# Attention pieces ahead of the up product and raw loads by head in a gated-attention and two-layer feed-forward kernel

**Profile.** One profiled execution on the slowest core, in us unless ns is written; L12 is line 12 of the kernel. 1 busy time (PEld: TensorE's weight loads), 2 busy tenths in 40 slices (PEclk: granted clock), 3 DMA queues, 4 the chain that ended last, 5 costly groups with the idle time before them and its releaser, 6 DMA issues.

```text
span 1089.8 us, 24095 instructions
## 1 busy us (share of the span) xinstructions
PE 956.1 (88%) x9864; PEld 928.1 (85%) x9864; DVE 601.0 (55%) x1176; ACT 435.7 (40%) x849; POOL 252.8 (23%) x296
## 2 busy tenths in 40 slices
PE   0034688899899899998999999999999999999998
PEld 0034587898898888988989999999999999999998
DVE  6637569478486694885864447533333333333332
ACT  2001335444544445444445555433333333333333
POOL 4433342143242322432320124300101010101000
PEclk9999889899999999999999999999999999999999
DMA  8562761821733527327333304100000000000000
GB/s 188 135 139 58 164 122 29 182 52 54 164 64 104 102 52 169 67 64 152 64 91 64 83 27 127 36 1 23 1 22 23 1 23 1 22 1 23 1 22 22
DMA packets 164909, 74.61 MB, mean 68 GB/s; under 512 B 132864, under 2 KB 150976, under 8 KB 164800
## 3 DMA queue, kind: packets, MB, share of 16 engines
q1 hardware_dynamic: 154576, 57.15, 23.1%
q10 hardware_dynamic: 10224, 15.93, 6.4%
HBM read 51.12 MB, written 20.74 MB: 66 GB/s over the span
## 4 chain that ended last, share of the span: by engine, by line
PE 56%; issue 15%; DVE 12%; POOL 6%; DMA 3%; ACT 3%; ACTq 3%; SPq 2%; POOLq 0%; DVEq 0%
PE acc_ps L512 9%; PE acc_ps L514 9%; PE acc_ps L513 9%; PE h_ps L512 9%; PE h_ps L514 9%; PE h_ps L513 9%; DVE prod L745 4%; ACTq L238 3%; DVE St L806 2%; POOL x_mid L929 2%; DVE h_ps L867 1%; DVE sS L749 1%; ACT g L661 1%; POOL ba L935 1%; PE at_ps L404 1%
## 5 line engine op out<-in xcount | busy, mean ns | idle before, releaser
L867 DVE SCALAR_TENSOR_TENSOR h_ps<-g,h_ps 128x384 f32<-128x384 f32 x256 | 143.7, 561 | 310.1 <-ACT g L666 179.1
L574 ACT ACTIVATE g_hi<-h_ps 128x384 fp32r<-128x384 f32 x256 | 125.8, 491 | 183.4 <-DVE h_ps L867 183.4
L512 PE MATMUL acc_ps<-g_hi,wb_hi 128*128 128x384 f32 x384 | 140.4, 366 | 14.5 <-ACT x_mid L574 10.0
L666 ACT ACTIVATE g<-h_ps,half_bias 128x384 f32<-128x384 f32 x128 | 74.5, 582 | 170.2 <-PE h_ps L514 170.1
L661 ACT ACTIVATE g<-h_ps,half_bias 128x384 f32<-128x384 f32 x128 | 74.6, 583 | 156.8 <-PE h_ps L514 139.7
L512 PE MATMUL h_ps<-x_hi,wa_hi 128*128 128x384 f32 x384 | 131.4, 342 | 2.2 <-DVE wa_lo L826 2.2
L514 PE MATMUL acc_ps<-g_hi,wb_lo 128*128 128x384 f32 x384 | 131.2, 342 | 0.0
L513 PE MATMUL acc_ps<-g_lo,wb_hi 128*128 128x384 f32 x384 | 131.1, 342 | 0.0
L514 PE MATMUL h_ps<-x_hi,wa_lo 128*128 128x384 f32 x384 | 131.0, 341 | 0.0
L513 PE MATMUL h_ps<-x_lo,wa_hi 128*128 128x384 f32 x384 | 130.9, 341 | 0.0
L514 PE MATMUL acc_ps<-wa_hi,g_lo 128*128 128x384 f32 x384 | 128.3, 334 | 0.0
(11 more groups left out here) (125 smaller groups left out, 1716.5 us busy)
## 6 DMA issues: line engine op xcount, KB each, us to landing
pT<-d_p SPq DMA_DIRECT2D x32, 168.0 KB, 3.0
x_mid<-in_q ACTq DMA_DIRECT2D x32, 144.0 KB, 4.4
d_k<-x_mid SPq DMA_DIRECT2D x16, 288.0 KB, 2.7
d_e<-prod SPq DMA_DIRECT2D x16, 288.0 KB, 2.5
d_q<-x_mid SPq DMA_DIRECT2D x16, 288.0 KB, 3.4
kS<-d_e SPq DMA_DIRECT2D x64, 72.0 KB, 2.6
tm<-d_q SPq DMA_DIRECT2D x64, 72.0 KB, 2.6
tm<-d_k SPq DMA_DIRECT2D x64, 72.0 KB, 2.6
```

The costliest lines, as they stand in the source:

```text
L512: nc.tensor.matmul(out_ap, hi_l, hi_r, start=start, stop=False, skip_group_check=True)
L574: return nc.scalar.activation(dst, src, ACT.Copy, **kw)
L666: nc.scalar.activation(g[:, s % 2, :], h_ps[:, s % HBANKS, 0:U], ACT.Relu, bias=half_bias[:, 1:2], scale=1.0).then_inc(s_sq, 1)
L867: nc.vector.scalar_tensor_tensor(full, g[:, s % 2, :], ops[0], full, ops[1], ops[2]).then_inc(s_g, 1)
```

**Starting point.**

| | before |
|---|---|
| time, median of 3 runs | 1096.35 us (1090.06 to 1097.07) |
| profiled execution's own time | 1091.71 us |
| its span | 1089.8 us |
| TensorE matmul, busy | 956.1 us (88%) |
| VectorE, busy | 601.0 us (55%) |
| ScalarE, busy | 435.7 us (40%) |
| GpSimd, busy | 252.8 us (23%) |

**Computes.**

```python
for t in range(S):
    state = alpha[:, :, t, :, None] * state + einsum('bhd,bhe->bhde', k[:, :, t], v[:, :, t])
    y[:, :, t] = einsum('bhd,bhde->bhe', q[:, :, t], state)
x = y.transpose(0, 2, 1, 3).reshape(B * S, H * D)          # 3072 x 384
h = x @ w_in;  g = where(h >= 1, h, where(h <= -1, 0, (h + 1)**2 / 4));  x = g @ w_out
h = x @ w_in2; out = (h * clip(h + 3, 0, 6) / 6) @ w_out2
```

**Patch.** The inner products of a pair and the additions of the next move ahead of the up product of their step, and the states ahead of the join of theirs; ScalarE writes attention's outputs ahead of the gate. Raw loads become one transfer for each head of the pairs (two a tensor, where there were four, one for each pair), in steps 12, 13 and 14. Of VectorE's rows 9 and 10, both in step 8, row 10 moves to step 9. SyncE writes q back ahead of the keys weighted for the end (e).

```diff
@@ -46,7 +46,7 @@
 
 def block_slots():
 
-    return {1: (0, 1), 2: (2,), 4: (3,), 5: (4, 5), 6: (6, 7), 7: (8,), 8: (9, 10), 10: (11,)}
+    return {1: (0, 1), 2: (2,), 4: (3,), 5: (4, 5), 6: (6, 7), 7: (8,), 8: (9,), 9: (10,), 10: (11,)}
 
 
 def place(s):
@@ -337,11 +337,11 @@
                     load_tm(n + 3)
                 if unit_ok(b):
                     n = PAIRS * b
-                    write_k(b)
-                    write_e(b)
-                    write_q(b)
                     if b:
                         load_v(n)
+                    write_k(b)
+                    write_q(b)
+                    write_e(b)
                     load_kS(n)
                     load_tm(n)
                     write_S(b)
@@ -488,6 +488,16 @@
                         additions(k + 1)
                     intra(k)
 
+            def between_pairs(a, s):
+                k, part = place(s)
+                n = PAIRS * a + k
+                if unit_ok(a) and part == 2:
+                    intra(n)
+                    if k + 1 < PAIRS:
+                        additions(n + 1)
+                if unit_ok(a) and s == 0:
+                    additions(n)
+
             def attention(u, s):
                 a, b = u + 1, u + 2
                 k, part = place(s)
@@ -495,16 +505,10 @@
                 if a == 0:
                     opening(s)
                 elif unit_ok(a):
-                    if s == 0:
-                        additions(n)
                     if part == 0:
                         to_dims(n)
                     if part == 1:
                         products(n)
-                    if part == 2:
-                        intra(n)
-                        if k + 1 < PAIRS:
-                            additions(n + 1)
                 if unit_ok(b) and s == 13:
                     block_decays(b)
 
@@ -558,8 +562,12 @@
                 if (u, s) == (0, 0):
                     for i in range(LAG):
                         up(i)
+                if u >= 0 and (u, s) != (0, 0):
+                    between_pairs(u + 1, s)
                 if u >= 0:
                     up(u * FS + s + LAG)
+                if (u, s) == (0, 0):
+                    between_pairs(u + 1, s)
                 attention(u, s)
                 if u >= 0:
                     down(u * FS + s)
@@ -578,20 +586,26 @@
                     src = v[0, 2 * ORDER[n] + h, 0:U, :]
                     act.dma_start(vv[r0:r1, n], src.rearrange("(c t) d -> t c d", t=CHUNK)).then_inc(s_v[n], 16)
 
-            def next_raw(b, s):
-
-                if s == 13:
-                    act.wait_ge(s_qt, 3 * b)
-                    act.wait_ge(s_kh, 5 * b)
-                    act.wait_ge(s_dpad, b)
-                    raw(act, ba, alpha, b, s_ra)
-                if s == 14:
-                    act.wait_ge(s_qo, 32 * b)
-                    raw(act, bq, q, b, s_rq)
-                if s == 15:
-                    act.wait_ge(s_ko, 32 * b)
-                    act.wait_ge(s_kend, b)
-                    raw(act, bk, k, b, s_rk)
+            def next_raw(t, dram, b, signal):
+                for h in range(2):
+                    src = dram[b // HALVES].rearrange("(p h) (z b r) d -> h z p b (r d)", h=2, z=HALVES, r=ROWS)[
+                        h, b % HALVES]
+                    act.dma_start(t[:, h].rearrange("p r d -> p (r d)"), src).then_inc(signal, 16)
+
+            def next_alpha(b):
+                act.wait_ge(s_qt, 3 * b)
+                act.wait_ge(s_kh, 5 * b)
+                act.wait_ge(s_dpad, b)
+                next_raw(ba, alpha, b, s_ra)
+
+            def next_q(b):
+                act.wait_ge(s_qo, 32 * b)
+                next_raw(bq, q, b, s_rq)
+
+            def next_k(b):
+                act.wait_ge(s_ko, 32 * b)
+                act.wait_ge(s_kend, b)
+                next_raw(bk, k, b, s_rk)
 
             def w_high(j):
                 hi, _, src = group_parts(j)
@@ -704,15 +718,22 @@
                         gate(i)
                         g_high(i)
                 if u >= 0:
+                    outputs(u + 1, s)
                     gate(u * FS + s + LAG)
                 if (u, s) in W_SPLIT:
                     w_high(W_SPLIT[u, s])
                 attention(u, s)
                 if u >= 0:
                     g_high(u * FS + s + LAG)
-                outputs(u + 1, s)
-                if unit_ok(u + 3) and s in (13, 14, 15):
-                    next_raw(u + 3, s)
+                if u < 0:
+                    outputs(u + 1, s)
+                if unit_ok(u + 3):
+                    if s == 12:
+                        next_alpha(u + 3)
+                    if s == 13:
+                        next_q(u + 3)
+                    if s == 14:
+                        next_k(u + 3)
                 if u >= 0 and s == FS - 1:
                     finish(u)
             for s in range(L2, LAST):
@@ -726,8 +747,8 @@
         def _(dve):
             def row(b, i):
                 if i == 0:
-                    dve.wait_ge(s_rq, 64 * (b + 1))
-                    dve.wait_ge(s_rk, 64 * (b + 1))
+                    dve.wait_ge(s_rq, 64 + 32 * b)
+                    dve.wait_ge(s_rk, 64 + 32 * b)
                     if b:
                         dve.wait_ge(s_eo, 32 * b)
                 else:
@@ -830,6 +851,13 @@
                 dve.wait_ge(s_w2hi, j + 1)
                 nc.vector.tensor_tensor(lo, src, hi.bitcast(F32), ALU.subtract).then_inc(s_w2, 1)
 
+            def states_ahead(a, s):
+                k, part = place(s)
+                if unit_ok(a) and s == 0:
+                    states(PAIRS * a)
+                if unit_ok(a) and part == 2 and k + 1 < PAIRS:
+                    states(PAIRS * a + k + 1)
+
             def attention(u, s):
                 a, b = u + 1, u + 2
                 k, part = place(s)
@@ -844,14 +872,10 @@
                         levels(k + 1)
                         states(k + 1)
                 elif unit_ok(a):
-                    if s == 0:
-                        states(n)
                     if part == 0:
                         levels(n)
                     if part == 1:
                         keep(n)
-                    if part == 2 and k + 1 < PAIRS:
-                        states(n + 1)
                 if unit_ok(b):
                     for i in block_slots().get(s, ()):
                         row(b, i)
@@ -900,8 +924,12 @@
                     for i in range(LAG):
                         join(i)
                         g_low(i)
+                if u >= 0 and (u, s) != (0, 0):
+                    states_ahead(u + 1, s)
                 if u >= 0:
                     join(u * FS + s + LAG)
+                if (u, s) == (0, 0):
+                    states_ahead(u + 1, s)
                 attention(u, s)
                 if (u, s) in W_SPLIT:
                     w_low(W_SPLIT[u, s])
@@ -921,7 +949,7 @@
         def _(pool):
             def decay_keys(b, i):
                 if i == 1:
-                    pool.wait_ge(s_ra, 64 * (b + 1))
+                    pool.wait_ge(s_ra, 64 + 32 * b)
                 else:
                     pool.wait_ge(s_kh, 5 * b + i - 1)
                 pool.wait_ge(s_prod, ROWS * b + i)
```

**Forecast.** TensorE's work plus its waits was taken to set the time while attention and the first feed-forward share the core. Terms 12 + 6 - 2 = 16 us gave about 1080 us, range 1066 to 1092.

**Effect.** The kernel now needs 4.5% more time.

The changed kernel takes 1142.42 us (1139.15 to 1145.9, four runs) beside 1093.2 us for the kernel before, also over four runs: a ratio of 1.0454, with a 95% interval of 1.0386 to 1.0521. It is slower by about 49 us, where 16 us of gain were forecast.

What follows compares the result with a forecast made beforehand.

Steps and rivals of the forecast that it cites:

- The forecast on ScalarE's issues of raw loads: ScalarE, five units: six issues for twelve at about 0.45 us save 13.5 us, bounded by the 10.0 us accumulator wait; 6 taken.
- The transposes were to wait no longer for the states: TensorE's transposes of the next pair: states no longer wait for gate and join, so 12 of 17.3 us come back.
- The wait of the first down product for an emptied accumulator: First down product of a unit, waiting behind ScalarE's issues: 10.0 us in five times, of which 6 us come back.
- Two microseconds were set against this: Inner product of a pair loses an up product as cover for two selecting copies; 1.9 us wait now, 2 us added.
- the forecast's terms without the fewer issues: The forecast 16 us without the 6 for fewer ScalarE issues: 10 us, from states (12 gained) and selecting copies (2 lost).
- The strongest way to the other side: VectorE backed up: 28 pairs each stand about 1 us for the copies, 28 against 18 gained, 1106 us; slower by over 1%: 0.07.

**Why the prediction was wrong.**

The main cause of the loss is the form of the raw loads. One transfer for one head of all four pairs has a source whose outermost index takes four values, and it ran on 4 of the 16 DMA engines; one transfer for a pair, with 32 values there, ran on 16. The counts are read from the packets of ScalarE's queue beyond the 768 rows of a unit: 24 for 6 transfers by head, 192 for 12 by pair (4 and 16 each). While the loads ran, the DMA engines were mostly 20% busy with the loads by head and over 90% with those by pair. With the loads by pair put back and everything else of the change kept, the kernel took 1084.88 us in place of 1142.42. With the loads by head alone in the kernel before, it took 1138.45 us beside 1093.75. With the old number and size of transfers but only two values in the outermost index, it took 1275.82 us, and the DMA rate during the loads was 48 GB/s, against about 100 GB/s with four values. So the loads by head cost 44.7 us alone and 57.5 us on top of the other moves; where the further 12.8 us come from was not tried. The Trainium skill's page DMA: Bandwidth & Descriptors, section Why a DMA increments its semaphore by 16 and not by 1, gives the rule: a transfer issued by SyncE or ScalarE runs on the largest number of engines, up to 16, that divides the slowest index of both sides. The traces agree: 4-valued, 2-valued and 32-valued indices go with 4, 2 and 16 packets a transfer beyond the rows.

Point by point:

- The forecast on ScalarE's issues of raw loads, twelve a unit at about 0.45 us: "Six in place of twelve save about 2.7 us a unit in five units". This step failed, and not by the price of the issue: an issue by head took a median of 0.54 us, so six cost 3.3 us where twelve cost 5.4. The forecast priced the issue and took for granted that the transfer behind it stays as fast. The issue rows it leaned on for the larger size were SyncE's writes of q, with 128 values in the outermost index, and so said nothing of a source with four. While these loads ran, other transfers were held: SyncE's eight writes of the scores went from 5.5 to 16.1 us of issue in one unit, TensorE's waits for the operands that SyncE reads back (q and k for the transposes, the weighted keys for the additions) grew by 52.8 us over the run, and its busy time by 15.5 us at a lower granted clock.
- The transposes were to wait no longer for the states, and 12 of 17.3 us to come back. The mechanism was right: with the loads by pair, no wait of the transposes for the states is left, so the whole 17.3 us went from this wait.
- The wait of the first down product for an emptied accumulator was to give 6 of 10.0 us. With the loads by pair and twelve issues, one step earlier, 3.0 us of it went. What six issues on all engines would have given was not tried.
- Two microseconds were set against this, for TensorE waiting longer on the two copies that select the scores of a pair for its inner products. Right in kind and mis-sized: this wait went from 4.2 us over both banks (the forecast read the 1.9 us of one) to 15.8 us with the loads by pair (18.0 in the changed kernel), 11.6 us more: the inner products lost the up product that covered the copies.
- With the loads by pair the kernel gained 8.9 us, where the forecast's terms without the fewer issues make 10: near, but by luck, since the states gave 5.3 us more than the 12 taken and the copies cost 9.6 us more than the 2. By waits: 17.3 + 3.0 + 3.8 (a low part) less 11.6 for the copies and less 6.1 for the weighted keys, which SyncE now writes after q, leaves 6.4 us, near the 5.3 us between the two spans. How far each moved piece made its part of this was not tried alone.
- The strongest way to the other side was named as the copies, at 28 us. It was the wrong one: they cost under half of that, 13.8 us in the changed kernel, and the loss came through DMA, which the forecast had left out.

How the slow loads become lost time depends on what stands beside them. In the changed kernel SyncE's queue is held at the writes of the scores; with the loads by head in the old steps VectorE's first step for the next unit also waits for raw data (7.5 us in one unit); with the writes of the scores moved ahead of the loads these writes issue in 6 us, but the next transfers take 10 us each and the kernel needs 1168.34 us, in part perhaps because the writes put everything behind them 6 us later. So moving the eight writes was no cure. That the held transfers share those few engines with the raw loads fits all four kernels that load by head, but no run shows on which engines a transfer sits.

**What to carry to other kernels.**

Before transfers are merged to save issues, look at the outermost index of both sides as the transfer walks them, and at the packets and the DMA share of the same pattern in a trace: half the issues are a loss if the transfer then runs on a quarter of the engines. When a change slows the whole and TensorE waits for loads that it didn't touch, look at what else was in flight then. Moving a piece ahead of a product takes away the cover that this product gave to whatever the piece waits for; price that wait as if it stood bare.

**What the runs showed of the hardware.**

- The rate of the same rows (2304 bytes each) by the outermost index, other traffic included: mostly 150 to 250 GB/s with 32 values, about 100 with four, 48 with two, while a unit's loads were in flight.
- Beside transfers on few engines the issue of others is held: the eight small writes from SyncE took 5.5 us to issue beside the loads with 16 packets a transfer beyond the rows, and 13.4 and 16.1 us beside those with 4, though in all three cases the same 1.77 MB of raw rows were on the way. With 2 such packets a transfer ScalarE's own issues rose to as much as 5.75 us each.
- TensorE's granted clock fell to 0.55 and 0.60 in the eight microseconds that began in a wait of 4.58 us, and its 384-column matmuls then started 0.32 us apart where 0.17 is usual.
